# Attention in blocks of 48 queries instead of 64, with the values loaded by batch

## The edit

The blocks have 48 queries and 54 keys, so there are 12 of them, six side by side with six. A score product still has 64 queries on its columns (QM), of which 48 are used. A block's probabilities are padded from 54 to 64 columns, so that one transpose turns two blocks, onto partitions 0 to 53 and 64 to 117; the output products then have 54 contraction rows in one half of the array or the other. The pooled keys lie as 128 and 16. Values are loaded for four pairs (a batch) at once, in portions, the first batch by column halves, and the pooling and addition of values work on two pairs at a time and stand at other places of the steps. Queries and keys have four buffers. Three of the early weight quarters are asked for later. Two memsets clear the padding and two PSUM banks.

```diff
--- before.py
+++ after.py
@@ -45,14 +45,22 @@
 MASKED = -1e30
-QB = 64
+QM = 64
+QB = 48
 HALO = FACTOR - 1
 NKW = QB + 2 * HALO
 NJ = S // QB
-NST = (NJ + 1) // 2
+NST = NJ // 2
 SW = NST * NKW
+NE = NST // 2
+KHI = QM + NKW
+ROWS = NKW + 2
 WIN = [min(max(j * QB - HALO, 0), S - NKW) for j in range(NJ)]
+QS = [min(j * QB, S - QM) for j in range(NJ)]
+OFFS = (QS[0] - WIN[0], HALO, QS[NJ - 1] - WIN[NJ - 1])
+assert all(QS[j] - WIN[j] == HALO for j in range(1, NJ - 1))
 KD = SD // 2
+KQ = (P, SD - P)
 NQ = P
 NTOK = N // NQ
 LAG = 4
@@ -123,13 +131,12 @@
         put = packer(0, LOW)
         x_sb = put("x_sb", [NQ, SLOTX, NP_, P + E])
-        qb = put("qb", [P, 3, S])
-        kb = put("kb", [P, 3, S])
-        vwin = put("vwin", [NKW, 3, NJ, 2 * D])
-        vq = [put("vq0", [KD, 2, FACTOR, 2 * D])]
+        qb = put("qb", [P, 4, S])
+        kb = put("kb", [P, 4, S])
+        vwin = [put("vwin0", [QM + ROWS, NST, DM])]
         kd = put("kd", [P, 3, SD])
         QB_AT = SLOTX * XW * 4
-        KB_AT = QB_AT + 3 * S * 4
+        KB_AT = QB_AT + 4 * S * 4
         hot = at("hot", [NQ, MT + TILES[B - 2][1] - TILES[B - 2][0], P], F32, QB_AT)
         slot_no_i = at("slot_no_i", [NQ, P], I32, KB_AT)
         slot_no = at("slot_no", [NQ, P], F32, KB_AT + 4 * P)
@@ -140,6 +147,8 @@
         woutlo = at("woutlo", [P, NF, DM], F32R, SLOTB)
         wslot = at("wslot", [P, SLOTS * 2 * WE], F32, LOW)
+        vq = at("vq", [P, 2, FACTOR, DM], F32, LOW + SLOTB)
...
@@ -152,20 +161,19 @@
         zraw = at("zraw", [P, 2, KC, TB], F32, LOW + 2 * SLOTB + SLOTB // 2 + 4 * KB)
         zquart = [at(f"zquart{h}", [P, 2 - h, KC, P // QD, QD], F32, LOW + 2 * SLOTB + h * SLOTB // 2) for h in range(2)]
         put = packer(LOW + 2 * SLOTB, SLOTB)
-        pin = put("pin", [P, 3, 2, SW])
+        pin = put("pin", [P, 3, 2 * NST, QM])
...
         pool_a = put("pool_a", [P, S // 2])
         squares = put("squares", [NQ, 2, DM])
-        vq.append(put("vq1", [KD, 2, FACTOR, 2 * D]))
         put = packer(LOW + 3 * SLOTB, MISC)
-        pT = put("pT", [NKW, 2, 2, S])
-        pdT = put("pdT", [KD, 2, 2, 2, SD])
+        pT = put("pT", [KHI, 2, 2, NE * P])
+        pdT = put("pdT", [P, 2, 2, 2, SD])
         od_sb = put("od_sb", [P, 2, SD])
         qd = put("qd", [P, 3, SD])
-        vd = put("vd", [KD, 3, 2, 2 * D])
-        vpool = put("vpool", [KD, 2, 2, 2, 2 * D])
+        vd = put("vd", [P, 2, 2, 4 * D])
+        vpool = put("vpool", [P, 2, 2, 4 * D])
         put = packer(LOW + 3 * SLOTB, MISC)
         xr = put("xr", [P, 2, XW])
         xThi = put("xThi", [P, KC * P], F32R)
...
@@ -435,26 +444,22 @@
             def load_qk(g):
                 b, p = divmod(g, NP_)
-                sp.dma_start(qb[:, g % 3, :], qT[b, p]).then_inc(s_qk[g % 3], 16)
+                sp.dma_start(qb[:, g % 4, :], qT[b, p]).then_inc(s_qk[g % 4], 16)
                 if g:
-                    sp.dma_start(kb[:, g % 3, :], kT[b, p]).then_inc(s_qk[g % 3], 16)
-
-            def load_v(g):
-                b, p = divmod(g, NP_)
-                cols = slice(p * 2 * D, (p + 1) * 2 * D)
-                for j in (0, NJ - 1):
-                    sp.dma_start(vwin[:, g % 3, j, :], vtok[b, WIN[j]:WIN[j] + NKW, cols])\
-                        .then_inc(s_vw[g % 3], 16)
-                mid = vtok[b, WIN[1]:WIN[1] + NKW, cols]
-                mid = bass.AP(tensor=mid.tensor, offset=mid.offset, ap=[[DM, NKW], [QB * DM, NJ - 2], [1, 2 * D]])
-                sp.dma_start(vwin[:, g % 3, 1:NJ - 1, :], mid).then_inc(s_vw[g % 3], 16)
-
-            def load_vq(g):
-                b, p = divmod(g, NP_)
-                for c in range(2):
-                    rows = vtok[b, c * KD * FACTOR:(c + 1) * KD * FACTOR, p * 2 * D:(p + 1) * 2 * D]
-                    sp.dma_start(vq[g % 2][:, c, :, :], rows.rearrange("(p r) n -> p r n", r=FACTOR))\
-                        .then_inc(s_vq[g % 2], 16)
+                    sp.dma_start(kb[:, g % 4, :], kT[b, p]).then_inc(s_qk[g % 4], 16)
+
+            def load_v(b, part, cols=slice(0, DM)):
+                for a, j, n in VPARTS[part]:
+                    rows = min(ROWS, S - WIN[j + n - 1])
+                    src = vtok[b, WIN[j]:WIN[j] + rows, cols]
+                    src = bass.AP(tensor=src.tensor, offset=src.offset, ap=[[DM, rows], [QB * DM, n], [1, cols.stop - cols.start]])
+                    sp.dma_start(vwin[b % 2][a * QM:a * QM + rows, j % NST:j % NST + n, cols], src)\
...
@@ -465,32 +470,38 @@
             load_qk(0)
             load_qk(1)
             load_qk(2)
-            load_vq(0)
-            load_v(0)
+            first, second = slice(0, 4 * D), slice(4 * D, DM)
+            load_vq(0, 0, first)
+            load_vq(0, 1, first)
+            load_qk(3)
+            for part in range(NP_):
+                load_v(0, part, first)
             for s in range(NPAIR):
                 sp.wait_ge(s_score, 2 * (s + 1))
                 if s == 0:
                     sp.wait_ge(s_down0, 1)
-                if s + 3 < NPAIR:
-                    load_qk(s + 3)
-                if s == 0:
-                    load_vq(1)
-                if s < 2:
-                    load_v(s + 1)
-                if 2 <= s:
-                    sp.wait_ge(s_vp, s - 1)
-                    load_vq(s)
-                if s >= 4:
-                    sp.wait_ge(s_o6, s - 3)
-                    load_v(s - 1)
+                if s + 4 < NPAIR:
+                    load_qk(s + 4)
                 if s in QUARTER_AT:
                     load_quarter(*divmod(QUARTER_AT.index(s), 4))
+                if s == 0:
+                    load_vq(0, 0, second)
+                    load_vq(0, 1, second)
+                if s in (1, 2):
+                    load_v(0, 2 * s - 2, second)
+                    load_v(0, 2 * s - 1, second)
+                if s >= NP_ - 1 and s - (NP_ - 1) < NP_ * (B - 1):
+                    b, part = divmod(s - (NP_ - 1), NP_)
+                    if b >= 1 and part == 0:
+                        sp.wait_ge(s_o6, NP_ * b)
+                    load_v(b + 1, part)
+                if s % NP_ >= NP_ - 2 and s // NP_ + 1 < B:
+                    sp.wait_ge(s_vp, s + 1)
+                    load_vq(s // NP_ + 1, s % NP_ - (NP_ - 2))
+            sp.wait_ge(s_vp, NPAIR)
             load_quarter(1, 0)
-            sp.wait_ge(s_o6, NPAIR - 3)
-            load_v(NPAIR - 1)
             load_quarter(1, 1)
             sp.wait_ge(s_wfirst[1], 32)
-            load_quarter(1, 2)
             sp.wait_ge(s_zrow, 16)
             for b in range(B - 2):
...
@@ -527,6 +538,7 @@
                 if t + 1 < E:
                     zero_rows(t + 1)
                 if t == 1:
+                    load_quarter(1, 2)
                     load_quarter(1, 3)
                 if t >= 3:
                     store_y(t - 3)
@@ -562,22 +574,22 @@
             gp.memset(identb[:], 0.0)
             gp.memset(band[:], 0.0)
+            gp.memset(pin[:, :, :, NKW:], 0.0)
             gp.memset(ident[:], 1.0).then_inc(s_pool_tmp, 1)
             gp.wait_ge(s_pool_tmp, 1)
...
                 gp.wait_ge(s_rs, g + 1)
-                p_ = pin[:, g % 3].rearrange("p i (s n) -> p (i s) n", n=NKW)
+                p_ = pin[:, g % 3, :, 0:NKW]
                 r = rs[:, g % 2, 0:2 * NST].unsqueeze(2).broadcast_to([P, 2 * NST, NKW])
                 gp.tensor_tensor(p_, p_, r, ALU.mult).then_inc(s_pm, 1)
-            def pool_v(g):
-
-                gp.wait_ge(s_vq[g % 2], 32 * (g // 2 + 1))
-                if g >= 2:
-                    gp.wait_ge(s_dv, g - 1)
-                v4 = vq[g % 2]
-                gp.tensor_tensor(vpool[:, g % 2, 0], v4[:, 0, 0:2, :], v4[:, 0, 2:4, :], ALU.add)
-                gp.tensor_tensor(vpool[:, g % 2, 1], v4[:, 1, 0:2, :], v4[:, 1, 2:4, :], ALU.add).then_inc(s_vp, 1)
+            def pool_v(n):
+
+                b, half, c = n // NP_, n // 2 % 2, n % 2
+                if n < 2:
+                    gp.wait_ge(s_vq_half, 32)
+                else:
+                    gp.wait_ge(s_vq[c], 16 * (b + 1))
+                if n >= 2:
+                    gp.wait_ge(s_dv, n - 1)
+                v4 = vq[0:KQ[c], c, :, half * 4 * D:(half + 1) * 4 * D]
+                gp.tensor_tensor(vpool[0:KQ[c], n % 2], v4[:, 0:2, :], v4[:, 2:4, :], ALU.add).then_inc(s_vp, 1)
             def indices(b):
...
@@ -672,16 +687,16 @@
                     gp.dma_start(xs[DUMMY:DUMMY + P, :], zrow[:]).then_inc(s_zrow, 16)
                 if 2 <= s <= NPAIR:
                     normalise(s - 1)
-                if s >= 8 and 0 <= s - 1 < NPAIR:
-                    pool_v(s - 1)
                 if s + 2 < NPAIR:
                     pool_qk(s + 2)
                 if s == 0:
                     constants_as_floats()
                 if s == 1:
                     normalise(s - 1)
-                if 0 <= s - 1 and s < 8:
-                    pool_v(s - 1)
+                    pool_v(0)
+                    pool_v(1)
```

(198 more changed lines are left out.)

38 lines of the change are left out of this document (19 added, 19 removed).

## The program it belongs to

```python
B, H, S, D = q.shape          # 4, 8, 576, 64
factor = 4
q_d, k_d, v_d = (x.reshape(B, H, S // factor, factor, D).mean(axis=3) for x in (q, k, v))
out_d = sm_attn(q_d, k_d, v_d)                 # softmax(q k^T / 8) v
out_up = np.repeat(out_d, factor, axis=2)
mask = np.abs(pos[:, None] - pos[None, :]) < factor
scores = np.where(mask, scale * q @ k^T, -1e9)
out_local = softmax(scores) @ v
x = out_up + out_local                         # to [B * S, H * D]
# then, unchanged: the experts on x (2304 x 512), and the last two layers (512 -> 2048 -> 512)
```

## Where the time went without the edit

| | before |
|---|---|
| median of 3 runs | 857.36 us (857.11 to 859.42) |
| the profiled execution's own time, and its span | 864.15 us, 862.4 us |
| PE busy, share of the span | 842.5 us, 98% |
| DVE, ACT, POOL busy | 548.3, 508.0, 201.0 us |
| 20 to 60 us: PE, DVE, ACT, POOL busy | 38.46, 28.31, 29.63, 28.66 us |
| 100 to 140 us: the same | 38.80, 30.73, 33.59, 29.42 us |
| DMA packets, of them under 512 B and under 2 KB | 78148, 37896, 57208 |
| DMA packets of 0 to 135 us, of them under 512 B and under 2 KB | 26807, 1852, 21148 |

### Its profile

The page is one execution under the profiler, slowest core; times in us unless marked ns, Lnnn a source line. Parts: engine busy times, 40 slices in busy tenths (PEclk is TensorE's granted clock), DMA queues, the critical chain, the costliest instruction groups (busy, mean ns, idle before and its releaser), DMA issues.

```text
span 862.4 us, 16121 instructions
## 1 busy us (share of the span) xinstructions
PE 842.5 (98%) x5813; PEld 722.7 (84%) x5816; DVE 548.3 (64%) x800; ACT 508.0 (59%) x911; POOL 201.0 (23%) x279
## 2 busy tenths in 40 slices
PE   6998999999999999999999999999999999999998
PEld 3787778788888888888888999998999999999997
DVE  6778777999999999999986563233243233234222
ACT  4788787889888988898895542223223223223222
POOL 7677765741001032420001002002002001001000
PEclk9999999999999999999999999999999999999999
DMA  9599887367487376521103102202201200300001
GB/s 226 172 219 216 232 242 258 137 213 289 169 312 266 113 261 197 168 81 39 38 25 72 14 2 76 35 1 73 37 0 56 49 5 36 64 9 15 23 1 37
DMA packets 78148, 96.62 MB, mean 112 GB/s; under 512 B 37896, under 2 KB 57208, under 8 KB 73984
## 3 DMA queue, kind: packets, MB, share of 16 engines
q1 hardware_dynamic: 68032, 47.89, 21.9%
q0 software_dynamic: 9872, 47.53, 15.7%
q10 hardware_dynamic: 176, 0.31, 0.1%
HBM read 72.97 MB, written 18.81 MB: 106 GB/s over the span
## 4 chain that ended last, share of the span: by engine, by line
PE 84%; POOL 7%; issue 3%; SPq 2%; DVE 2%; DMA 2%; ACT 1%; POOLq 0%; DVEq 0%; ACTq 0%
PE banks L1099 77%; PE banks L1161 2%; POOL pin L612 2%; PE banks L1106 1%; DMA vwin<-in_vtok 1%; PE banks L1081 1%; POOL vpool L620 1%; POOL vpool L621 1%; POOL pool_a L600 1%; SPq L446 1%; POOL pool_a L603 1%; DVE elo L1857 1%; SPq L456 1%; POOL qd L601 1%; DMA kb<-in_kT 0%
## 5 line engine op out<-in xcount | busy, mean ns | idle before, releaser
L1857 DVE TENSOR_TENSOR elo<-wslot,ehi 128x1024 fp32r<-128x1024 f32 x196 | 237.5, 1227 | 18.7 <-ACT ehi L1410 12.0
L1410 ACT ACTIVATE ehi<-wslot 128x1024 fp32r (+1 forms) x196 | 205.9, 1059 | 18.6 <-PE banks L1099 17.7
L1958 DVE SCALAR_TENSOR_TENSOR fg<-fraw 128x384 f32<-128x384 f32 x96 | 53.6, 558 | 212.1 <-ACT fraw L1534 211.6
L1534 ACT ACTIVATE fraw<-banks 128x384 f32<-128x384 f32 x96 | 47.2, 492 | 227.5 <-PE banks L1099 227.5
L1099 PE MATMUL banks<-zhi,winhi 128*128 (+1 forms) x384 | 129.6, 338 | 0.2 <-DVE winlo L1875 0.2
L1099 PE MATMUL banks<-zhi,winlo 128*128 (+1 forms) x384 | 129.5, 337 | 0.0
L1099 PE MATMUL banks<-zlo,winhi 128*128 (+1 forms) x384 | 129.0, 336 | 0.0
L1099 PE MATMUL banks<-wouthi,flo 128*128 128x512 f32 x288 | 114.0, 396 | 0.0
L1099 PE MATMUL banks<-woutlo,fhi 128*128 128x512 f32 x288 | 113.7, 395 | 0.0
L1099 PE MATMUL banks<-wouthi,fhi 128*128 128x512 f32 x288 | 112.1, 389 | 0.5 <-issue 0.3
L833 POOL DMA_INDIRECT out_x<-o_sb,row_tok x15 | 14.7, 978 | 311.6 <-ACT o_sb L1525 308.6
(11 more groups left out here) (239 smaller groups left out, 1444.3 us busy)
## 6 DMA issues: line engine op xcount, KB each, us to landing
wslot<-in_w POOLq DMA_DIRECT2D x24, 1024.0 KB, 7.1
wslot<-in_w SPq DMA_DIRECT2D x8, 1024.0 KB, 6.1
xr<-xs SPq DMA_DIRECT2D x25, 272.0 KB, 3.3
ys<-y_sb SPq DMA_DIRECT2D x25, 256.0 KB, 2.6
qb<-in_qT SPq DMA_DIRECT2D x16, 288.0 KB, 5.1
vq<-in_vtok SPq DMA_DIRECT2D x32, 144.0 KB
kb<-in_kT SPq DMA_DIRECT2D x15, 288.0 KB, 8.3
vwin<-in_vtok SPq DMA_DIRECT2D x16, 245.0 KB
```

The lines of the kernel that those rows point to most:

```text
L1410: act.activation(ehi[:, ring_at(k), :], wslot[:, chunk_cols(offs[dt], matrix, half, c)], ACT.Copy).then_inc(s_ehi, 1)
L1534: act.activation(fraw[:, f % 2, :], banks[:, f % 2, 0:TB], ACT.Copy).then_inc(s_fhev, 1)
L1857: dve.tensor_tensor(elo[:, ring_at(k), :], wslot[:, chunk_cols(offs[dt], matrix, half, c)], ehi[:, ring_at(k), :].bitcast(F32), ALU.subtra ...
L1958: dve.scalar_tensor_tensor(out=fg[:, f % 2, :], in0=fraw[:, f % 2, :], scalar=0.01, in1=fraw[:, f % 2, :], op0=ALU.mult, op1=ALU.max).then ...
```

## Expected

The prediction took PE as nearly the limit of the attention, with the POOL and DVE loop and DMA loads beside it; 857.4 - 10 - 4 + 1 gave about 844 us, and it predicted 845 us, range 837 to 853.

## On the chip

Run time went up by 0.66%.

| | before | after |
|---|---|---|
| median | 858.38 us (856.53 to 863.31, 8 runs) | 864.67 us (860.94 to 871.25, 8 runs) |
| ratio after / before | | 1.0066, 95% interval 1.0043 to 1.0090 |
| the profiled execution: own time, span | 864.15 us, 862.4 us | 863.18 us, 861.5 us |
| start of the first expert product | 143.20 us | 142.23 us |
| from there to the end of the span | 719.2 us | 719.2 us |

The account below looks back on a forecast made before the run.

Parts of the forecast that it names:

- PE's saving of 6 to 13 us: Attention steps on PE: shorter transposes and output products, less added score instructions, save 0.4 to 0.8 us a step over 16 steps.
- shorter transposes and outputs: PE, each attention step: first transposes save 0.25 us, second about 0.3; output products fall from 1.15 to 0.75 to 1.1 us.
- the added scores: PE, each attention step: score products with more instructions give back 0.1 to 0.3 us.
- The loop of POOL and DVE is opened: Attention: moving DVE's addition of pooled values to the step's end frees POOL, which waits 1.81 us for DVE's sums.
- 2 to 5 us back from DMA: Attention loads: 2 KB value rows instead of 512 B relieve DMA, returning 2 to 5 us over the stage.
- The start and the later weights: Clearing at the start and larger first loads cost about 1 us; later weights still land in time for the experts.
- The rival: Attention: PE bound by instruction count, large loads delay queries and weights, experts start late; about 861 us, chance of slower 0.07.

## Afterwards

### Why the prediction was wrong

Predicted was 845 us (837 to 853), faster by about 13 us; measured is 864.67 us against 858.38 us.

**The main cause.** PE runs out of instructions, and the prediction had no term for it. Of what PE saves, nothing is left: from 20 us to the first expert product it works 110.4 us in place of 115.8, 5.3 us less, and stands idle for 6.9 us without waiting for any semaphore, in place of 1.7, 5.2 us more (over the whole attention 9.7 against 3.1 us). Each such gap that was looked up ended 2.4 to 2.8 us after a 16 KB packet on the instruction queue had started, and from the first to the sixth the gaps stand 500, 500, 999, 248 and 1247 of PE's records (products and weight loads) apart, near whole multiples of 250. With three quarters of the values' loads left out, and the engines' work the same, the kernel took 857.09 us, 7.6 us less than the changed one, and the gaps after 20 us fell from 6.9 to 0.3 us, while PE was busy for the same 110 us. In the changed kernel PE waits for no load after 20 us, so the missing loads act through the instructions, as far as the waits show. The changed kernel has 6136 matmul records of PE in place of 5813, most of the 323 more in the 16 steps of the attention, and its steps are quicker, so the next 16 KB are needed sooner; that this is why the kernel before, with DMA just as full, has fewer gaps is argued and not shown. On top of the gaps comes the lower clock that goes with them, below.

**PE's saving of 6 to 13 us.** The prediction summed shorter transposes and outputs, less the added scores, to 0.4 to 0.8 us a step. That was right at its lower end: an undisturbed step takes 6.23 us, before 6.66. Its terms were near (transposes 0.19 and 0.33 us, outputs 0.31, scores 0.14 back). One was missing: the pooled products, split into 128 and 16 keys, take 0.79 us in place of 0.54. What failed is the step from there to the time: the prediction let PE's saving reach the end whole, and it is gone again in the gaps.

**"The loop of POOL and DVE is opened".** The prediction took the 1.81 us that POOL waits for DVE's sums, behind an addition that waits for POOL, for a limit of the step. In the kernel before, with this addition moved to the end of the step alone, the time was 861.85 us against 858.72 us, a ratio of 1.0040 (1.0007 to 1.0072): no gain, rather 3 us lost (about half of it beside a mean clock of 0.996 against 0.998). At its old place the addition ran while POOL stood still and took 522 ns; at the new one it meets POOL at work and takes 943 ns there, 1052 and 1326 ns (128 and 16 partitions) in the changed kernel. In the changed kernel it costs little: put back, the time is 863.17 us, 1.5 us less and within the noise.

**"2 to 5 us back from DMA".** The claim that rows of 2 KB relieve DMA was right: its share fell from 0.97 to 0.80 from 60 to 100 us, and with the values back in rows of 512 B the kernel took 874.34 us, where PE waited 5.30 us for one of the loads. But the prediction took the 4 us that PE lost in these 40 us for waits for loads. The waits of that trace say otherwise: 1.7 us were a gap for instructions, 1.4 us a wait for DVE's addition of the pooled values (before it POOL had waited 0.6 us for the load of values to pool), 0.5 us one for DVE's sum of the outputs, and only 0.4 us a direct wait for a load. The waits for values did go, but in the same 40 us PE is busy 36.23 us in place of 35.85, and the gaps for instructions there are 2.5 us in place of 1.7.

**The clock.** The prediction had no term for it, and most of the 6 us between the two medians goes with it. The time of an execution follows its mean granted clock in both kernels. The kernel before took 856.1 to 859.5 us in the 17 of 44 executions with a mean clock of 1.0, and 859.9 to 865.0 us in the nine with 0.995 or 0.996. The changed kernel never had 1.0: it took 860.94 us at 0.998, 863.13 and 863.18 us at 0.995, and up to 871.25 us at 0.984. The averages are 0.992 and 0.998, and 0.006 of 860 us is 5.2 us, an estimate of the work that PE loses by it. So at the same clock the two kernels are about equally long, as the two traced executions are (0.995 each): the saving and the gaps cancel. The low clock stands near idle time of PE: in the changed kernel it is 1.2 GHz for 3.4 us from 17.04 us, behind the gap of 2.79 us that ends at 16.28 us, and for 3.4 us from 34.10 us, behind the gap of 1.48 us that ends at 33.19 us; in the kernel before once, for 6.8 us from 18.34 us, within a wait of 4.15 us for POOL. Not each gap is followed by it, as those of 1.61 and 1.99 us at 73.54 and 103.00 us show. Without the later loads of values the mean clock was 0.996 to 0.998 in all ten executions, 0.997 on average, which by the same estimate is some 4 of the 7.6 us. That the late instructions are what lowers the clock in the executions that were not traced is argued from this and not shown.

**The start and the later weights.** About 1 us was put down for the start, and none for the weights. From the first expert product to the end both kernels take 719.2 us, so the later weights cost nothing. At the start a gap of 2.79 us ends at 16.28 us after, in the score products; before, PE had spent that time with its warming products and POOL had such a gap, of 2.66 us, that ends at 16.16 us; PE then waited 4.15 us for POOL. The first transposes start at 20.53 us in place of 20.19 us, so in these two traces the start costs 0.3 us.

**The rival** named for the other side (bound by the number of instructions; large loads hold things back) came near: 861 us said, 864.67 measured. But it was meant as time that PE spends on issuing, and as queries and weights that come late; what came late were the instructions.

**What stays open.** With the later loads of values gone the steps take still 6.5 to 7.6 us from 62 to 112 us and not 6.23 us, with short waits for ScalarE's row evictions, POOL and DVE; neither the loads nor the addition explains that. How much of the gaps belongs to the number of instructions alone wasn't separated: with 10 of 24 score products left out the kernel took 858.73 us and the gaps fell to 7.6 us, but those behind 20 us only from 6.9 to 6.6 us, and the products have their own time too. Nor was it separated what in the loads makes instructions late: with the values in rows of 512 B the gaps behind 20 us were 2.2 us, though the kernel was slower in all.

### What to carry to other kernels

Cutting work into more and smaller products shortens PE's columns but lengthens its program, and a program of this density is itself a load on DMA: about 16 KB for each step of 6 to 7 us, which has to land in time among the data. Before such a change, look in the trace for idle time of PE that no semaphore ends and for packets of the instruction queue shortly ahead of it, and count what large transfers are asked for at that time. An operation of DVE that stands in POOL's idle time may look like a link of a slow loop and yet be at its cheapest place.

### What the runs showed that was not expected

- A gap of PE of 0.6 to 2.8 us in the middle of like products ends 2.4 to 2.8 us after a 16 KB packet on the instruction queue starts, in six gaps of the changed kernel and in one of before. The gaps stand at the same places of the program in several variants, near whole multiples of 250 of PE's records apart.
- An execution of this kernel takes about 0.9 us more for each 0.001 that its mean granted clock is lower (an estimate from 860 us); the executions of the changed kernel come near it, with 863.1 us at 0.995 and 871.25 us at 0.984, 8.1 us for 0.011. The packets themselves keep their engine for about 1 us (27.2% of 16 engines over 0.25 us are 1.09 us).
- The addition of 256 elements a partition on DVE takes 482 to 540 ns while POOL stands still and 828 to 1326 ns on average beside POOL at work; one of 16 partitions took 2.08 us beside POOL's normalisation.
- The same values in rows of 512 B instead of 2 KB cost 8 to 10 us, with the same bytes (874.34 against 864.67 us in different jobs; ratios to before 1.0161 and 1.0066).
